# Linear attention and two expert layers: row-stationary single tiles with h transposed on TensorE, and a peeled first unit in each layer

**Profile.** One profiled execution on the slowest core, in us unless ns is written; L12 is line 12 of the kernel. 1 busy time (PEld: TensorE's weight loads), 2 busy tenths in 40 slices (PEclk: granted clock), 3 DMA queues, 4 the chain that ended last, 5 costly groups with the idle time before them and its releaser, 6 DMA issues.

```text
span 1570.5 us, 29990 instructions
## 1 busy us (share of the span) xinstructions
PE 1469.3 (94%) x10718; PEld 1367.0 (87%) x10719; DVE 833.3 (53%) x1714; ACT 537.1 (34%) x802; POOL 189.6 (12%) x173
## 2 busy tenths in 40 slices
PE   7999999999992999999999999965999999999996
PEld 7999999999991988898989989864988988999995
DVE  5677777676762545636446545433335555334532
ACT  4455445444551414323324324123123233122310
POOL 1001101100135000101011100011101111001100
PEclk9999999999995999999999999986999999999998
DMA  3443324323315123414442323124144134144111
GB/s 99 122 141 90 124 75 133 113 77 126 106 35 213 27 95 94 138 47 143 141 146 81 97 86 90 41 72 157 47 145 149 37 135 149 47 155 148 44 42 40
DMA packets 127926, 159.04 MB, mean 101 GB/s; under 512 B 54284, under 2 KB 101388, under 8 KB 119696
## 3 DMA queue, kind: packets, MB, share of 16 engines
q1 hardware_dynamic: 115984, 125.03, 26.2%
q0 software_dynamic: 11760, 33.25, 5.6%
q10 hardware_dynamic: 144, 0.28, 0.1%
HBM read 120.95 MB, written 43.69 MB: 105 GB/s over the span
## 4 chain that ended last, share of the span: by engine, by line
PE 93%; DVE 2%; DMA 2%; issue 1%; SPq 1%; POOL 0%; ACT 0%; DVEq 0%; POOLq 0%; ACTq 0%
PE ps L1164 11%; PE ps L1166 11%; PE ps L1165 11%; PE ps L1076 10%; PE ps L1178 10%; PE ps L1179 9%; PE ps L1180 9%; PE ps L1046 7%; PE ps L1018 3%; PE ps L1142 2%; PE ps L1019 2%; PE ps L1020 2%; PE ps L1032 2%; PE ps L1135 1%; PE ps L1062 1%
## 5 line engine op out<-in xcount | busy, mean ns | idle before, releaser
L1164 PE MATMUL ps<-xT_hi,w_hi 128*128 128x256 f32 (+1 forms) x1376 | 396.4, 288 | 67.4 <-DVE xT_lo L923 64.6
L1166 PE MATMUL ps<-xT_lo,w_hi 128*128 128x256 f32 (+1 forms) x1376 | 391.0, 284 | 0.0
L1165 PE MATMUL ps<-xT_hi,w_lo 128*128 128x256 f32 (+1 forms) x1376 | 390.8, 284 | 0.0
L1164 PEld LDWEIGHTS ps<-xT_hi,w_hi 128*128 128x128 f32 x1376 | 266.8, 194 | 72.5 <-DVE xT_lo L923 67.3
L625 ACT ACTIVATE hT_hi<-ps 128x512 fp32r<-128x512 f32 (+1 forms) x172 | 97.7, 568 | 649.1 <-PE ps L1166 649.1
L935 DVE SCALAR_TENSOR_TENSOR hT_lo<-ps,hT_hi 128x512 fp32r<-128x512 f32 (+1 forms) x172 | 112.3, 653 | 346.6 <-ACT hT_hi L625 346.6
L1165 PEld LDWEIGHTS ps<-xT_hi,w_lo 128*128 128x128 f32 x1376 | 267.0, 194 | 1.2
L1166 PEld LDWEIGHTS ps<-xT_lo,w_hi 128*128 128x128 f32 x1376 | 266.7, 194 | 0.0
L1178 PE MATMUL ps<-w_hi,hT_hi 128*128 128x512 f32 x640 | 253.3, 396 | 0.0
L1179 PE MATMUL ps<-w_lo,hT_hi 128*128 128x512 f32 x640 | 250.5, 391 | 0.0
L1180 PE MATMUL ps<-w_hi,hT_lo 128*128 128x512 f32 x640 | 250.0, 391 | 0.0
(11 more groups left out here) (156 smaller groups left out, 1887.7 us busy)
## 6 DMA issues: line engine op xcount, KB each, us to landing
w_raw<-w SPq DMA_DIRECT2D x64, 1024.0 KB, 6.7
qk<-qk_in SPq DMA_DIRECT2D x64, 320.0 KB, 3.9
xs<-routed SPq DMA_DIRECT2D x156, 128.0 KB, 3.1
vv<-v_in SPq DMA_DIRECT2D x32, 256.0 KB, 3.2
routed<-nobody_row SPq DMA_DIRECT2D x16, 264.0 KB, 3.6
v_last<-v_last_in SPq DMA_DIRECT2D x32, 64.0 KB, 2.9
xs<-routed SPq DMA_DIRECT2D x24, 64.0 KB, 3.7
out<-ys,id_i POOLq DMA_INDIRECT x46
```

Source lines behind the costliest of these rows:

```text
L1164: t_.matmul(o, hi[:, k, cols], xT_hi[:, k, 0:w * P], start=(k == 0), stop=False)
L1165: t_.matmul(o, lo[:, k, cols], xT_hi[:, k, 0:w * P], start=False, stop=False)
L1166: last = t_.matmul(o, hi[:, k, cols], xT_lo[:, k, 0:w * P], start=False, stop=(k == KT - 1))
```

**Timings so far.**

- time, median of three runs: 1574.86 us
- profiled execution, its time: 1572.51 us
- its span: 1570.5 us
- TensorE busy: 1469.3 us (94%)
- VectorE busy: 833.3 us (53%)
- ScalarE busy: 537.1 us (34%)
- GpSimd busy: 189.6 us (12%)
- mean granted TensorE clock: 0.966
- chain of waits, TensorE's share: 93%
- one weight split on VectorE (L809), mean: 2.28 us
- one eviction of the second product (L954), mean: 0.75 us
- TensorE's granted clock, 488 to 510 us: 0.50
- units: 37 double, 6 single

**Task.**

```python
def phi(x):
    proj = np.einsum('bhsd,df->bhsf', x, w_phi)
    proj = proj - np.max(np.abs(proj), axis=-1, keepdims=True)
    return np.concatenate([np.exp(proj), np.exp(-proj)], axis=-1)
q_p, k_p = (phi(q), phi(k))
kv = np.einsum('bhsf,bhsd->bhfd', k_p, v)
z = np.sum(k_p, axis=2)
x = num / den                      # q_p @ kv, q_p @ z + 1e-6

logits = x @ w_gate                # layer 1; layer 2 has no output gate
e_idx = np.argmax(logits, axis=1)
for e in range(E):                 # E = 8, w1 512 x 1024, w2 1024 x 512
    mask = e_idx == e
    h = np.maximum(x[mask] @ w1[e], 0.0)
    ye = h @ w2[e]
    out[mask] = gate_w[mask, None] * eom[mask, e, None] * ye
```

**Patch.** A single unit now has the rows stationary in the first product (24 matmuls of 512 columns in place of 96 of 128). ScalarE applies the ReLU into `h_sb`, TensorE transposes it in two halves of four blocks, and ScalarE and VectorE split the transposed halves. The first two tiles of expert 0 become a unit of their own ahead of the expert loops; their rows are read once the batches that hold them have been scattered (`late` is 1, or 2 if expert 0 has fewer than 256 rows by then). The first unit has no routing in it. Later units wait for `s_gate` at 2, which GpSimd raises after all fills have been issued and the last rows and the first fill have landed. Expert 0 has four tiles at least. The rest of the diff moves unit numbers by one.

```diff
+        late = [sb(f"late{l}", [1, 1], I32) for l in range(2)]
+        h_sb = sb("h_sb", [P, FF])
+        ps_HT = [bank(3), bank(0)]
...
             for l in range(2):
-                sp.wait_ge(s_plan[l], 1)
-
+                sp.wait_ge(s_late[l], 1)
+                needed = sp.value_load(late[l][0:1, 0:1], min_val=1, max_val=2)
                 if l == 0:
-                    sp.wait_ge(s_sent, 16 * B * RT)
+                    sp.wait_ge(s_sent, 16 * RT * (B - 1))
                 else:
                     n = all_units(sp, 0)
+                    wait_alone(sp, s_sent2, n * 32 - 16)
+                    wait_alone(sp, s_xsfree[0], n + 1)
+                wait_alone(sp, s_gate[l], needed)
+                load_blocks(0, 2, l)
+
+                if l == 0:
+                    sp.wait_ge(s_lgsb, B)
+                    sp.wait_ge(s_xold, B)
+                else:
                     wait_alone(sp, s_Y[0], n * 2)
                     sp.wait_ge(s_wlo, (E + 1) * PIECES)
-                    for c in range(PIECES):
-                        load_piece(sp, c, E + 1, 1)
-                    wait_alone(sp, s_sent2, n * 32 + 48)
-                sp.wait_ge(s_fill_first[l], 16)
+                for c in range(PIECES):
+                    load_piece(sp, c, l * E + 1, 1)
+                sp.wait_ge(s_plan[l], 1)
+                sp.wait_ge(s_gate[l], 2)
...
             def send_fill(l):
-                pool.wait_ge(s_plan[l], 1)
+                pool.wait_ge(s_fillrow[l], 1)
                 for e in range(E):
                     scatter(routed[l], last_row, fill_i[l][:, e:e + 1], nobody_row[:, :],
-                            s_fill[l] if e else s_fill_first[l])
+                            s_fill[l] if e else s_last[l])
+                pool.wait_ge(s_last[l], LAST[l])
+                pool.sem_inc(s_gate[l], 1)
...
# ScalarE
+                def relu(u, half, l=l):
+                    act.wait_ge(s_H[l], u * 4 + (2 * half + 1))
+                    a.activation(h_sb[:, half * BANK:(half + 1) * BANK], ps_H[half], ACT.Relu).then_inc(s_HThi[l], 1)
+
+                def hT_hi_half(u, half, l=l):
+                    act.wait_ge(s_H[l], u * 4 + (2 * half + 2))
+                    w = FT // 2
+                    a.activation(hT_hi[:, half * w:(half + 1) * w, 0:P],
+                                 ps_HT[half].rearrange("p (f t) -> p f t", t=P), ACT.Copy).then_inc(s_HThi[l], 1)
...
# VectorE
+                def single(par, pair, u, l=l):
+                    hT_lo_half(u, 0)
+                    if l == 0:
+                        take_logits(u)
+                        choose_next(u)
+                    hT_lo_half(u, 1)
+                    rows_T(u + 1, 0)
+                    rows_T(u + 1, 1)
+                    xT_lo_part(u + 1, 0)
+                    xT_lo_part(u + 1, 1)
+                    if l == 0:
+                        route_b_next(u)
+                    evict(u, 0, 1)
+                    evict(u, 1, 1)
...
-                expert_loops(dve, l, unit, wait=False)
-                if l == 0:
-                    n = all_units(dve, 0)
-                    take_logits(n)
-                    choose_next(n)
-                    route_b_next(n)
-                    make_plan(1)
+                if l == 1:
+                    n = all_units(dve, 0)
+                    rows_here(1)
+                    take_logits(n)
+                    choose_next(n)
+                    route_b_next(n)
+                    make_fill(1)
                 rows_T(0, 0)
                 rows_T(0, 1)
                 xT_lo_part(0, 0)
                 xT_lo_part(0, 1)
                 take_meta(0)
+                make_plan(l)
+                unit(2, 0, 0, 0, 0, 0)
+                expert_loops(dve, l, unit)
...
# TensorE
+                    for k in ks:
+                        t_.matmul(ps_H[half], xT_hi[:, k, 0:P], hi[:, k, cols], start=(k == 0), stop=False)
+                        t_.matmul(ps_H[half], xT_hi[:, k, 0:P], lo[:, k, cols], start=False, stop=False)
+                        last = t_.matmul(ps_H[half], xT_lo[:, k, 0:P], hi[:, k, cols], start=False, stop=(k == KT - 1))
...
+                def h_T(u, half, l=l):
+                    pe.wait_ge(s_HThi[l], u * 4 + (2 * half + 1))
+                    for f in range(FT // 2):
+                        last = t_.transpose(ps_HT[half][:, f * P:(f + 1) * P],
+                                            h_sb[:, half * BANK + f * P:half * BANK + (f + 1) * P], ident[:, :])
+                    last.then_inc(s_H[l], 1)
...
+                def single(par, u, l=l):
+                    first_of_single(u, 0, par, range(KT))
+                    if l == 0:
+                        next_T(u, 0)
+                    first_of_single(u, 1, par, range(KT // 2))
+                    h_T(u, 0)
+                    if l == 0:
+                        next_T(u, 1)
+                    first_of_single(u, 1, par, range(KT // 2, KT))
+                    if l == 0:
+                        next_logits(u)
+                    second_of_single(u, par, range(0, 2))
+                    h_T(u, 1)
+                    second_of_single(u, par, range(2, FT // 2 + 2))
+                    if l == 0:
+                        next_ranks(u)
+                    second_of_single(u, par, range(FT // 2 + 2, FT))
...
+                pe.wait_ge(s_wlo, (l * E + 1) * PIECES)
+                unit(2, 0, 0, 0, 0, 0)
                 expert_loops(pe, l, unit, start=new_expert)
```

More of the change, by code:

```diff
@@ L119, in build_program @@
         tiles_i = sb("tiles_i", [1, E], I32)
+        first = sb("first", [1, E])
+        min_tiles = sb("min_tiles", [1, E])
+        pairs_f = sb("pairs_f", [1, E])
+        rows_i = sb("rows_i", [1, E], I32)
+        late_f = [sb(f"late_f{l}", [1, 1]) for l in range(2)]
+        late = [sb(f"late{l}", [1, 1], I32) for l in range(2)]
         units_f = sb("units_f", [1, E])
@@ L246, in build_program @@
         s_plan = [sem(f"s_plan{l}") for l in range(2)]
-        s_fill_first = [sem(f"s_fill_first{l}") for l in range(2)]
+        s_late = [sem(f"s_late{l}") for l in range(2)]
+        s_last = [sem(f"s_last{l}") for l in range(2)]
+        s_gate = [sem(f"s_gate{l}") for l in range(2)]
+        s_fillrow = [sem(f"s_fillrow{l}") for l in range(2)]
         s_fill = [sem(f"s_fill{l}") for l in range(2)]
@@ L291, in expert_loops @@
                     n = eng.value_load(plan[l][0:1, bass.ds(pair * 2 + par, 1)], min_val=1, max_val=CAP // (2 * P))
-                    u0 = eng.value_load(plan[l][0:1, bass.ds(pair * 2 + (par + E), 1)], min_val=0, max_val=UNITS)
+                    u0 = eng.value_load(plan[l][0:1, bass.ds(pair * 2 + (par + E), 1)], min_val=0, max_val=UNITS) + 1
                     odd = eng.value_load(plan[l][0:1, bass.ds(pair * 2 + (par + 3 * E), 1)], min_val=0, max_val=1)
@@ L313, in load_piece, with routes @@
             eng.dma_start(w_raw[par][:, c * PC:(c + 1) * PC], w12[bass.ds(g * P, P), c * PC:(c + 1) * PC]).then_inc(s_raw[c], 16)
+        def routes(l, u):
+            return l == 0 and not isinstance(u, int)
         def has_next(eng, l, par, pair):
             guard = ExitStack()
-            if l == 1 and par == 1:
+            if par == 0:
+                guard.enter_context(eng.If(pair > 0))
+            elif l == 1:
                 guard.enter_context(eng.If(pair < E // 2 - 1))
@@ L353, in _ @@
                 for e in range(E):
-                    sp.dma_start(routed[l][e * CAP + P:e * CAP + 2 * P, :], nobody_row[:, :]).then_inc(s_pre[l], 16)
+                    for t in range(1, 2 if e else 4):
+                        sp.dma_start(routed[l][e * CAP + t * P:e * CAP + (t + 1) * P, :], nobody_row[:, :]).then_inc(s_pre[l], 16)
                 load_pairs(pairs_loaded, pairs_loaded + 1)
@@ L392, in load_rows @@
                 def load_rows(w, par, pair, u, j, u0, l=l):
-                    sp.wait_ge(s_xsfree[l], u + 1)
-                    load_blocks((pair * 2 + par) * CAP + j * (2 * P), w, l)
+                    row = sp.value_load(rows_i[0:1, bass.ds(pair * 2 + par, 1)], min_val=0, max_val=(E - 1) * CAP)
+                    wait_alone(sp, s_xsfree[l], u)
+                    load_blocks(row + j * (2 * P), w, l)
                     if w == 2:
@@ L459, in scatter, with send_batch @@
                                      bounds_check=last, oob_is_err=False).then_inc(done, 16)
-            def send_batch(b):
+            def send_batch(b, done=s_sent):
                 wait_alone(pool, s_pos, b + 1)
                 for t in range(RT):
-                    scatter(routed[0], last_row, pos_i[:, t:t + 1], x_old[:, t, :], s_sent)
+                    scatter(routed[0], last_row, pos_i[:, t:t + 1], x_old[:, t, :], done)
             def split_lo_first(c):
@@ L491, in _, with send_next @@
             scatter(routed[1], last_row, id_i[:, 0:1], nobody_row[:, :], s_sent2)
-            def send_next(w, par, pair, u, j, u0):
-                wait_alone(pool, s_ysout, u + 1)
```

(124 more changed lines are left out.)

80 lines of the change are left out of this document (40 added, 40 removed).

**Forecast.** The prediction took TensorE as the bottleneck, busy for 94% of the span. From 1574.9 us it took 41 for the two boundaries and 27 for the singles, giving 1507 us, range 1490 to 1528.

**Effect.** Change in run time: -5.6%.

The kernel takes 1484.55 us (median of four runs, 1484.01 to 1486.69) against 1573.57 us for the kernel before on the same footing. The ratio is 0.9436, interval 0.9418 to 0.9454: 89.0 us less. The profiled execution after took 1486.69 us, its span is 1485.0 us. First its page: busy time of the engines, then TensorE's busy share and granted clock in 40 slices of the span (tenths). The last line is TensorE's busy share in the kernel before. In such lines PE is TensorE, PEld its weight loads, DVE VectorE, ACT ScalarE, POOL GpSimd and SP SyncE, and L1267 is a line of the kernel.

The account below looks back on a forecast made before the run.

Parts of the forecast that it names:

- The starts: Pauses ahead of both expert layers: TensorE starts some 22 and 23.5 us sooner; about 41 us net of the two boundaries.
- the singles: Six units of one tile: 5 us less each, 30 us, of which 27 were counted.
- What the second unit gives back: Next tile pair after each layer's first unit waits for all eight fills: about 4 us lost per layer, 8 in all.
- dropping one round of routing: One round of routing without rows is dropped: about 3.5 us saved.
- The singles of layer 1: Single tile read at 1292.1 to 1309.99: 17.9 us becomes 12.9, including about 1 us of waits.
- The singles of layer 0: No separate estimate: counted among the six singles at 5 us less each.
- the caution: Six singles: of the 30 us worked out, only 27 were counted.
- upper case, with the waits doubled: Waits in the singles and at the second unit come out double: 1525 us.
- The feared way to a slower kernel: After the changed boundaries, TensorE's clock stays low for some 150 us of work: costs 75 us, gives 1582; slower: chance 0.03.

**Why the prediction was too small: both halves came, but the singles of layer 0 were mis-sized.**

The forecast was 1507 us, 1490 to 1528; the time is 1484.55, below the range. The main cause of the gain is the one forecast: TensorE, which is the bottleneck, no longer stands still for long ahead of each layer, and single tiles (units of one tile of 128 rows) need fewer matmuls. With the old singles put back, the peeled first units alone gave 46.8 us; the kernel before with the new singles alone gave 41.0; together that is 87.8 of the measured 89.0. The starts had been put at 41 us and the singles at 27.

The time is 22 us below the forecast. The two traces place 18 of these: 8.4 in the singles of layer 0, 5.1 at the starts, 2.9 in a pause that the forecast did not have, 1.8 in the singles of layer 1. The other 4 lie between executions: the medians differ by 89.0 us and the profiled ones by 85.8, and the kernel before had a median 1.3 us lower than the 1574.9 that the sum began with.

- **The starts.** That TensorE would begin 22 us earlier in layer 0 and 23.5 in layer 1 was right: the traces show 22.1 and 22.9. In layer 0 the path was the forecast one, 3.1 us from the last positions to the first matmul. In layer 1 it was 4.3 instead of 3.4, since the read of the rows, asked for after the last eviction, landed 1.1 us after VectorE was ready for it. Reading the first unit's rows early is most of the gain: with these rows read after the fills again, the kernel took 36.5 us more.
- **What the second unit gives back.** The forecast took 8 us off, 4 in each layer, because the second unit's rows come behind all eight fills. TensorE waited for them for 1.1 us in layer 0 and not at all in layer 1, whose first unit was 0.3 us longer than before. In layer 0 the forecast had the rows at 511, the second unit ready at 517 and the first one done at 513; they came at 509.3, 514.7 and 513.7. This term was mis-sized by about 6 us; against it, dropping one round of routing gave 2.9 where 3.5 had been counted.
- **The singles of layer 1.** The sum of 24 and 24 matmuls at 0.23, eight transposes and 1 us of waits made 12.9 us; they take 12.7 to 13.1 and save 4.9 each, as worked out. The 3 us then taken off the saving of all six had no row behind them. What the sum did not separate: moving the next rows' subtraction ahead of the eviction, with the old matmuls, saved 1.6 us in each of these by itself.
- **The singles of layer 0.** This is the step that failed most. One single of layer 1 was read and its saving used for all six (5 us each, 4.5 after the caution), but the two in layer 0 saved 8.7 each: 8.4 us more in all. They took 23.9 us in the kernel before, not 17.8: they also route the rows of the unit before them, and in both TensorE's granted clock fell. In the old form 128-column matmuls run on either side of the 16 logits matmuls of 8 columns, and TensorE's timeline of the kernel before shows the fall behind those:

```profile
802.07 0.28 PE L1165 MATMUL ps<-xT_hi,w_lo 128*128 128x128 f32 x1
802.18 0.28 PE L1166 MATMUL ps<-xT_lo,w_hi 128*128 128x128 f32 x1
802.30 1.90 PE L1142 MATMUL ps<-consts,yT 128*128 128x8 f32 x16
...
804.55 0.42 PE L1164 MATMUL ps<-xT_hi,w_hi 128*128 128x128 f32 x1
804.77 0.41 PE L1165 MATMUL ps<-xT_hi,w_lo 128*128 128x128 f32 x1
804.98 0.41 PE L1166 MATMUL ps<-xT_lo,w_hi 128*128 128x128 f32 x1
```

  The spacing goes from 0.11 to 0.21 us with no pause in between, and the granted clock is 0.50 for 6.8 us, from 804.25. With the logits moved behind the first product, the clock stayed up in one of the two old singles, and that one took 20.8 us, 3.1 less; with the first product's matmuls made 256 columns wide (one run) it stayed up in both. So 3.1 us is what the fall cost each of them; the rest, about 0.7 us that each saved beyond those of layer 1, was not taken apart. After the change the two windows of these singles read 1.00 (0.86 before; the third number from the end):

```profile
767.80:783.00 15.20, 15.11 (x86) 12.37 (x85) 7.72 (x23) 5.65 (x10) 1.84 (x1) 1.00 0.43 134
884.20:899.40 15.20, 15.11 (x86) 12.37 (x85) 6.83 (x22) 5.65 (x10) 0.00 (x0) 1.00 0.37 113
```

- **The pause at the third unit.** The new singles also took away 2.9 us at the end of layer 0's third unit, which the forecast did not have: 2.8 us in which TensorE waited for nothing that the trace shows. It is in all five profiled kernels with the old singles and in none of the three with the new ones. In each of the five, one 16 KB transfer of the instruction queue starts inside the pause (588.83 in the kernel before, with the pause from 588.24 to 591.00); in the three others the last such transfer starts 2.5 to 2.8 us ahead of the fourth unit, while TensorE is still at work. Leaving out the routing, the old single's code has 120 matmuls for the first expert to step over, the new one's 56 with its transposes. The Trainium skill, "Runtime: NRT & Kernel Launch", section "Instruction fetch mechanics", says that a taken branch to code outside the prefetched window makes the sequencer fetch it before it can go on. The transfers inside the pauses agree with that; which engine they were for the trace does not say, and that they were the cause was not shown.

The forecast's upper case, with the waits doubled, adds up to 1521 by its own terms (1 us more in each of six singles, 4 at each start), not to 1525; nothing hung on it. The feared way to a slower kernel, a clock that stays low after the boundaries, did not come: the new starts ran at the low clock for 3.9 and 5.7 us, the old ones for 3.5 and 4.9.

**What to carry to other kernels.**

Before one instance of a repeated unit stands for all, list the length of every instance: here four singles took 17.8 us and two took 23.9, and the difference beyond the routing (2.9 us in a double unit) was the clock (3.1). A wait that follows a shortened one is best sized by the chain that ends it, step by step, and left at that; an allowance with no row behind it only moves the forecast. When matmuls are narrow and each needs its own weight load, turning the operands around can pay, and the order of the small work behind the last one can be had on its own for nothing (here 8 us in the six singles, 10.5 in the time of the kernel).

**What the runs showed of the hardware.**

- The granted clock fell without any pause of TensorE, among 128-column matmuls with 16 matmuls of 8 columns between or behind them: in both layer 0 singles of the kernel before, of the changed kernel with old singles and of the one with the moved subtraction, and in one of two with the logits moved. It never fell in the four singles of layer 1, which have no logits, nor in the two of layer 0 when their matmuls were 256 columns wide (one run). The low stretch lasted 6.8 us in five of the seven falls and 10.2 us in the other two. The Trainium skill, "TensorE: Matmul & The Clock Gate", section "What's actually happening", has two levels of this clock, 1.2 and 2.4 GHz; the spacings here, 0.21 and 0.11 us, agree with that.
- Weight load and matmul in pairs with 128 columns were spaced at 0.111 us and with 256 columns at 0.120, so half the width saved about 8%.
- Four reads of 128 KB at the boundary of the layers landed in 6.4 to 7.8 us, counted from the last one's issue, in the five profiled kernels that ask for the next expert's 4 MB of weights 11 to 12 us ahead of them, in 4.3 us where these were asked for 16 us ahead, and in 3.7 us where the rows went first.
